# The first batch's states on VectorE, later loads, and the last tile's taps spread over two engines

### Which function is being tuned?

```python
for t in range(S):                                     # linear attention with a decaying state
    cur = einsum('bhd,bhe->bhde', u * k[t], v[t])
    y[t] = einsum('bhd,bhde->bhe', r[t], state + cur)
    state = w[t][..., None] * state + einsum('bhd,bhe->bhde', k[t], v[t])
x = y.transpose(0, 2, 1, 3).reshape(B, S, 384)
h = relu(x.T @ w_tok1) @ w_tok2                        # over the steps: 768 -> 256 -> 768
u = x + h.T
x = u + relu(u @ w_ch1) @ w_ch2                        # over the channels: 384 -> 1536 -> 384
gate = sigmoid(sum(conv_w[k] * x[t - 4 + k] for k in range(5)))
out = (gate * (x @ w_val)) @ w_out
```

### What was edited?

The states of super units 0 to 2 are made by VectorE at a new word R in the prologue, as one `scalar_tensor_tensor` a pair of heads and step; those of super units 3 and up stay on GpSimd. In the prologue T:0 stands ahead of L32:1, w:5 behind T:1, W:3 ahead of w:9. The loads of r, k and w of super unit 3 are issued when the program reaches L16:0. In the last tile ScalarE makes the first tap of two of three channel blocks ahead of the high parts, VectorE starts on each block as it is ready and makes the low parts among the taps, and the second fill takes 14 products in place of 22.

```diff
@@ -54,10 +54,11 @@
 
 
 
+
 PROLOGUE = """
     F:0 W:0 L2:0 L1:0 F:1 W:1 L4:0 w:0 F:2 L1:1 L2:1 L8:0 L4:1 w:1 W:2 L16:0 L8:1 L2:2 L16:1 w:2 L32:0 w:3 L4:2
-    L1:2 L8:2 w:4 L32:1 T:0 L16:2 D:0 w:5 L32:2 T:1 w:6 D:1 A:0 T:2 B:0 A:1 w:7 Z:0 F:3 B:1 w:8 D:2 L1:3 Z:1 P:0
-    A:2 w:9 W:3 B:2 Z:2 L2:3 w:10 P:1 L4:3 P:2 G1.0.0 G1.0.1
+    L1:2 L8:2 w:4 T:0 L32:1 L16:2 D:0 R:0 L32:2 T:1 w:5 w:6 D:1 R:1 A:0 T:2 B:0 A:1 w:7 Z:0 F:3 B:1 w:8 D:2 R:2
+    L1:3 Z:1 P:0 A:2 W:3 w:9 B:2 Z:2 L2:3 w:10 P:1 L4:3 P:2 G1.0.0 G1.0.1
 """
 FIRST = """
     L8:0 w:11 U.0.0 w:12 L16:0 F:1 C1.0.0 w:13 C1.0.1 w:14 L32:0 C2.0.0 w:15 C1.0.2 T:0 w:16 C2.0.1 C2.0.2 W:1
@@ -186,7 +187,7 @@
         INTO[(_n, _s)] = sum(copies(n, name) for n, name in INTO if landing(n) == landing(_n))
 
 
-KEEP = (12, 22)
+KEEP = (12, 14)
 
 LAST = (B - 1, TILES - 1)
 TOK1_CHUNKS = 2
@@ -339,7 +340,9 @@
 
         def states_until(s, q):
 
-            return STATES * (s // SUPERS) + QS * (s % SUPERS) + q
+            if s < SUPERS:
+                return PAIRS * (QS * s + q)
+            return STATES * (s // SUPERS - 1) + QS * (s % SUPERS) + q + PAIRS * STATES
 
         def chunks_of(s):
 
@@ -405,12 +408,14 @@
             load_weight(1)
             load_v(1)
             sp.dma_start(cw[:, :, :].rearrange("p d t -> p (d t)"), conv_d).then_inc(cw_in, 16)
-            load_rk(3)
             for kind, n, name in PROGRAM:
                 if kind == "weight" and n + 2 < NW:
                     load_weight(n + 2)
-                elif kind == "att" and name == "W" and (n == 1 or 3 <= n < NS - 1):
-                    load_w(max(n + 1, SUPERS))
+                elif kind == "att" and (n, name) == (0, "L16"):
+                    load_rk(SUPERS)
+                    load_w(SUPERS)
+                elif kind == "att" and name == "W" and SUPERS <= n < NS - 1:
+                    load_w(n + 1)
                 elif kind == "att" and name == "B":
                     if n == 1:
                         load_rk(4)
@@ -426,7 +431,7 @@
             def states(s):
 
                 first = QS * (s % SUPERS)
-                need(pool, y_done, 4 * (s - 1))
+                pool.wait_ge(y_done, 4 * (s - 1))
                 pool.wait_ge(decay_done[CH], s + 1)
                 pool.wait_ge(ds_sb, s + 1)
                 decay = decays(s, CH).rearrange("p (a q) -> p a q", q=QS)
@@ -438,11 +443,11 @@
                         pool.wait_ge(st_done, states_until(s, q))
                         nc.gpsimd.tensor_tensor(new, now, decay[:, :, q].unsqueeze(2).to_broadcast([RD, PAIRS, D]),
                                                 ALU.mult).then_inc(st_decayed, 1)
-                        pool.wait_ge(st_decayed, states_until(s, q) - s // SUPERS)
+                        pool.wait_ge(st_decayed, states_until(s, q) - states_until(SUPERS, 0) - s // SUPERS + 1)
                         nc.gpsimd.tensor_tensor(new, new, ds[0:RD, q], ALU.add).then_inc(st_done, 1)
 
             for kind, n, name in PROGRAM:
-                if kind == "att" and name == "D":
+                if kind == "att" and name == "D" and n >= SUPERS:
                     states(n)
 
         @block.scalar
@@ -520,6 +525,12 @@
                     if b:
                         act.wait_ge(mm_done, ring_filled(RING_USE[(b - 1, "U", i, 1)]))
                     copy(xs[:, HI, 2 * i:2 * i + 2, :], ps[:, bank:bank + 2, 0:DM]).then_inc(xh_done, 1)
+
+            def first_taps(dts):
+
+                for dt in range(dts.start, dts.stop):
+                    ins = nc.scalar.activation(gate3[:, dt, :], xf[:, dt, 0:TT], ACT.Copy, scale=cw[:, dt, 0:1])
+                return ins
 
             def dense(b, kind, j, g):
                 if kind == "G1":
@@ -544,18 +555,24 @@
                     if (b, j) != (0, 0):
                         before = (b, "O", j - 1, 1) if j else (b - 1, "O", TILES - 1, 1)
                         need(act, mm_done, ring_filled(RING_USE[before]))
+                    if (b, j) == LAST:
+                        act.wait_ge(x2_done, since(b, 2 * TILES, 2 * j + 1))
+                        for sc in range(2):
+                            act.wait_ge(out_dma[sc], since(b, TILES, j, times=16))
+                        for dt in range(2):
+                            first_taps(slice(dt, dt + 1)).then_inc(tap0_done, 1)
                     for n, part in enumerate(PARTS):
                         need(act, x2_done, since(b, 2 * TILES, 2 * j + n + 1))
                         copy(x2s[:, HI, part, :], xf[:, part, HALO:]).then_inc(x2_hi, 1)
-                elif kind == "tap" and g == 0:
+                    if (b, j) == LAST:
+                        first_taps(slice(2, DT)).then_inc(tap0_done, 1)
+                elif kind == "tap" and g == 0 and (b, j) != LAST:
                     if (b, j) == (0, 0):
                         act.wait_ge(cw_in, 16)
                         act.wait_ge(w_lo[0], (NW + 1) // 2)
                     for sc in range(2):
                         need(act, out_dma[sc], since(b, TILES, j, times=16))
-                    for dt in range(DT):
-                        ins = nc.scalar.activation(gate3[:, dt, :], xf[:, dt, 0:TT], ACT.Copy, scale=cw[:, dt, 0:1])
-                    ins.then_inc(tap0_done, 1)
+                    first_taps(slice(0, DT)).then_inc(tap0_done, 1)
                 elif kind == "gate":
                     need(act, tap_done, since(b, DVE_TAPS * TILES, DVE_TAPS * j + (8, 12)[g]))
                     nc.scalar.activation(gate3[:, PARTS[g], :], gate3[:, PARTS[g], :], ACT.Sigmoid)\
@@ -651,8 +668,27 @@
                 nc.vector.copy_predicated(out, may.unsqueeze(1).to_broadcast(list(out.shape)), src)\
                     .then_inc(into_done[landing(s)], 1)
 
+            def first_states(s):
+
+                need(dve, y_done, 4 * (s - 1))
+                dve.wait_ge(decay_done[CH], s + 1)
+                dve.wait_ge(ds_sb, s + 1)
+                decay = decays(s, CH).rearrange("p (a q) -> p a q", q=QS)
+                for q in range(chunks_of(s)):
+                    n = QS * s + q
+                    for p in range(PAIRS):
+                        now, new = st[0:RD, n % SLOTS, p], st[0:RD, (n + 1) % SLOTS, p]
+                        if n == 0:
+                            nc.vector.tensor_copy(new, ds[0:RD, q, p]).then_inc(st_done, 1)
+                        else:
+                            dve.wait_ge(st_done, states_until(s, q) - PAIRS + p + 1)
+                            nc.vector.scalar_tensor_tensor(new, now, decay[:, p, q:q + 1], ds[0:RD, q, p],
+                                                           ALU.mult, ALU.add).then_inc(st_done, 1)
+
             def att(s, name):
-                if name == "W":
+                if name == "R":
+                    first_states(s)
+                elif name == "W":
                     join_decays(s, 2)
                     carry(s, 1)
                     join_decays(s, 4)
@@ -682,6 +718,12 @@
 
             def relu_low(out, bank, hi):
                 return nc.vector.scalar_tensor_tensor(out, bank, 0.0, hi.bitcast(F32), ALU.max, ALU.subtract)
+
+            def low_part(b, j, n):
+
+                need(dve, x2_hi, since(b, 2 * TILES, 2 * j + n + 1))
+                nc.vector.tensor_tensor(x2s[:, LO, PARTS[n], :], xf[:, PARTS[n], HALO:],
+                                        x2s[:, HI, PARTS[n], :].bitcast(F32), ALU.subtract).then_inc(x2_lo, 1)
 
             def dense(b, kind, j, g):
                 if kind == "G1":
@@ -722,10 +764,9 @@
                     need(dve, c2_done, since(b, GROUPS * TILES, GROUPS * (j + 1)))
                     nc.vector.tensor_tensor(xf[:, 2, HALO:], ps[:, ACC + 1, 0:TT], xf[:, 2, HALO:], ALU.add)\
                         .then_inc(x2_done, 1)
-                    for n, part in enumerate(PARTS):
-                        need(dve, x2_hi, since(b, 2 * TILES, 2 * j + n + 1))
-                        nc.vector.tensor_tensor(x2s[:, LO, part, :], xf[:, part, HALO:],
-                                                x2s[:, HI, part, :].bitcast(F32), ALU.subtract).then_inc(x2_lo, 1)
+                    if (b, j) != LAST:
+                        for n in range(2):
+                            low_part(b, j, n)
                 elif kind == "tap":
                     if (b, j, g) == (0, 0, 1):
                         dve.wait_ge(cw_in, 16)
@@ -735,11 +776,15 @@
                     part, taps = PARTS[g > 2], (1, 2) if g % 2 else (3, 4)
                     n = DVE_TAPS * j + (0, 4, 8, 10)[g - 1]
                     for k, dt in [(k, dt) for k in taps for dt in range(part.start, part.stop)] if g else ():
+                        if k == 1 and (b, j) == LAST:
+                            dve.wait_ge(tap0_done, since(b, TILES, j + 1) + dt)
                         if k > 1:
                             need(dve, tap_done, since(b, DVE_TAPS * TILES, n if g > 2 else n - 1))
```

(2 more changed lines are left out.)

### What does the profiler show before the change?

One profiled execution on the slowest core, in us unless ns is written; L12 is line 12 of the kernel. 1 busy time (PEld: TensorE's weight loads), 2 busy tenths in 40 slices (PEclk: granted clock), 3 DMA queues, 4 the chain that ended last, 5 costly groups with the idle time before them and its releaser, 6 DMA issues.

```text
span 633.1 us, 22783 instructions
## 1 busy us (share of the span) xinstructions
PE 596.1 (94%) x10478; PEld 578.1 (91%) x10478; DVE 391.7 (62%) x628; ACT 218.0 (34%) x407; POOL 54.0 (9%) x88
## 2 busy tenths in 40 slices
PE   2588899999999999999999999999999999999997
PEld 2577889999999989999999999999999989999997
DVE  5797387785774784586584684586583362542616
ACT  3336636245134134125135135125133331322312
POOL 0003500300300200200300200200300200000000
PEclk9999699999999999999999999999999999999999
DMA  8912633211120030103111030103000000000000
GB/s 227 263 58 79 178 115 115 68 53 60 32 85 32 28 85 26 33 8 82 53 54 59 33 84 27 33 2 85 27 3 27 3 26 1 1 1 26 2 26 25
DMA packets 13327, 35.18 MB, mean 56 GB/s; under 512 B 1584, under 2 KB 7984, under 8 KB 11888
## 3 DMA queue, kind: packets, MB, share of 16 engines
q1 hardware_dynamic: 9776, 29.01, 16.3%
q10 hardware_dynamic: 3456, 4.72, 2.1%
HBM read 29.01 MB, written 4.72 MB: 53 GB/s over the span
## 4 chain that ended last, share of the span: by engine, by line
PE 83%; DVE 6%; issue 4%; ACT 3%; DMA 2%; POOL 1%; SPq 0%; DVEq 0%; ACTq 0%; POOLq 0%
PE ps L773 83%; DMA rk<-in_rk_dram 2%; DVE gate L740 2%; DVE rk L592 1%; POOL st L442 1%; POOL st L439 1%; ACT x2s L451 1%; DVE rk_next L592 1%; DVE at_next L651 0%; DVE gate L592 0%; DVE us L699 0%; DVE wp L592 0%; ACT gate L451 0%; DVE h L684 0%; ACT us L451 0%
## 5 line engine op out<-in xcount | busy, mean ns | idle before, releaser
L773 PE MATMUL ps<-us,ch 128*128 128x256 f32 x1296 | 165.6, 282 | 1.9 <-DVE us L699 1.4
L773 PE MATMUL ps<-hid,ch 128*128 128x256 f32 x1296 | 165.2, 282 | 0.0
L773 PEld LDWEIGHTS ps<-us,ch 128*128 128x128 f32 x1296 | 157.1, 188 | 4.1 <-DVE us L699 2.2
L773 PEld LDWEIGHTS ps<-hid,ch 128*128 128x128 f32 x1296 | 157.1, 188 | 1.0
L684 DVE SCALAR_TENSOR_TENSOR hid<-ps,hid 128x512 fp32r<-128x512 f32 x72 | 49.7, 691 | 152.6 <-ACT hid L541 152.2
L541 ACT ACTIVATE hid<-ps 128x512 fp32r<-128x512 f32 x72 | 42.8, 595 | 156.9 <-PE ps L773 156.9
L773 PE MATMUL ps<-rk 48*64 48x32 f32 (+1 forms) x2240 | 47.5, 243 | 18.4 <-DVE rk L592 12.1
L773 PEld LDWEIGHTS ps<-rk 48*64 48x64 f32 (+1 forms) x2240 | 44.1, 162 | 21.9 <-DMA ident<-in_ident_dram 11.4
L740 DVE SCALAR_TENSOR_TENSOR gate<-xf,cw,gate 128x256 f32<-128x256 f32 x144 | 62.1, 479 | 2.6 <-ACT gate L557 1.7
L592 DVE TENSOR_TENSOR rk<-rk,wp 112x1024 f32<-112x1024 f32 x35 | 43.6, 1245 | 11.6 <-PE ps L773 11.4
L439 POOL TENSOR_TENSOR st<-st,wp 112x192 f32<-112x192 f32 x40 | 24.9, 623 | 256.4 <-ACT ds L451 253.9
(11 more groups left out here) (84 smaller groups left out, 621.2 us busy)
## 6 DMA issues: line engine op xcount, KB each, us to landing
rk<-in_rk_dram SPq DMA_DIRECT2D x7, 896.0 KB, 6.7
w<-in_w_dram SPq DMA_DIRECT2D x12, 448.0 KB, 3.7
vs<-in_v_dram SPq DMA_DIRECT2D x12, 384.0 KB, 6.4
out_dram<-gate ACTq DMA_DIRECT2D x24, 192.0 KB, 1.9
rk_next<-in_rk_dram SPq DMA_DIRECT2D x5, 896.0 KB, 5.9
gate<-in_moe_w_ch_dram SPq DMA_DIRECT2D x6, 384.0 KB, 3.1
xf<-in_moe_w_ch_dram SPq DMA_DIRECT2D x6, 384.0 KB, 3.1
gate<-in_moe_w_tok_dram SPq DMA_DIRECT2D x2, 384.0 KB, 12.2
```

Of the source, the lines that this page charges most:

```text
L773: return nc.tensor.matmul(out, lhsT, rhs, start=start, stop=stop, skip_group_check=True, **kw)
```

### What were the times without the change?

| Stretch, us | PE busy | DVE busy | ACT busy | POOL busy | granted clock | DMA share | GB/s |
|---|---|---|---|---|---|---|---|
| 0 to 16 | 4.54 | 9.00 | 5.75 | 0.20 | 1.00 | 0.90 | 228 |
| 16 to 32 | 8.95 | 12.26 | 5.62 | 0 | 1.00 | 0.99 | 259 |
| 32 to 47 | 11.89 | 14.70 | 5.86 | 0 | 1.00 | 0.18 | 53 |
| 47 to 70 | 18.41 | 13.31 | 15.80 | 10.55 | 0.90 | 0.33 | 93 |
| 70 to 92 | 20.34 | 14.89 | 8.10 | 3.50 | 0.80 | 0.60 | 174 |
| 92 to 160 | 67.83 | 50.26 | 30.34 | 5.31 | 1.00 | 0.24 | 70 |
| 590 to 634 | 39.30 | 19.71 | 10.63 | 0 | 1.00 | 0.05 | 19 |

### What did the forecast say?

TensorE is busy nearly all the time from about 92 us, so gains must come from the prologue or last tile: 634.3 - 2.0 (prologue) - 1.5 (load) - 0.7 (last tile) = 630.1; predicted 630.0 us, range 626.5 to 632.5.

### Faster or slower?

The kernel needs nearly the same time, 0.4% less.

The changed kernel took 633.01 us, median of 20 runs (629.23 to 635.72), beside 634.4 us for the kernel before in 20 runs (633.04 to 638.48). The ratio is 0.996, 95% interval 0.9944 to 0.9976: 2.5 us faster, 1.5 to 3.6. Times in this case spread widely, and the ratio is surer than a difference of medians. The forecast started from 634.33 us; that times the ratio is 631.8 us (630.8 to 632.8), to be set beside the forecast of 630.0 and its range of 626.5 to 632.5. The bare median of 633.01 us lies above that range. The profiled execution took 632.04 us; its span is 630.2 us, 2.9 us under the one before. Single spans are used here for what happens in them, not for the gain.

The account below looks back on a forecast made before the run.

Parts of the forecast that it names:

- 2 us from the prologue: Prologue: states on VectorE and turned keys moved ahead; 2 us taken, less than the sum, since VectorE gets extra work.
- how VectorE was priced: Prologue: from rows of 0.17 and 0.20 us, a super unit's 12 to 16 operations cost about 3 us, mostly in gaps.
- The strongest case against it: Prologue: VectorE stays the limit, 44 operations (8 us) queue ahead of weights and levels; 636 us; slower was given 0.03.
- a removed wait of 1.67 us: Prologue: TensorE idles 1.67 us for GpSimd's state recurrence before super unit 1's output products, which start at 68.46.
- 0.8 us for the turned keys' earlier place: Prologue: keys ahead of one level and one weight split bring next products forward 0.8 us, estimated from a 0.83 us split.
- 1.5 us from the later load: First burst: moving the fourth rk load (0.9 MB, 3.5 us) to a DMA share of 0.18 gains 1.5 us.
- TensorE's waits of 2.71 and 3.89 us: Early prologue: TensorE stands still with no releaser, DMA share 0.99; most likely waiting for its instructions behind data.
- the last tile, 0.7 us forecast: Last tile: VectorE taps begin at about 619.3 instead of 621.05, less 1.0 us of low parts: 0.7 us left.
- the clock: From 70 to 92 us: granted clock of 0.80 could come back with less idling, or fall elsewhere; no size given.

### Why was the prediction right in its direction and too large in its sum?

The kernel became 2.5 us faster (ratio 0.996, 0.9944 to 0.9976); 4.3 were forecast, to 630.0 us from 634.33. By the ratio it is 631.8 us, inside the forecast range, whose upper end was 632.5. The main cause of the gain is the first batch's state recurrence on VectorE together with the new order of the prologue: these alone, on the kernel before, gave a ratio of 0.9967 (0.9943 to 0.999), 2.1 us. That they gain is shown; by what they gain is shown only in part.

**Right: 2 us from the prologue (2.1 measured, 0.6 to 3.6), and how VectorE was priced.** From operations of 0.17 and 0.20 us on neighbouring shapes the prediction took about 3 us for a super unit's states; 16 took 2.96 us and 12 took 2.24. The strongest case against it, VectorE as the limit with 8 more us of work in its queue, did not come about: VectorE was busy 16.86 of 23 us from 47 to 70, up from 13.31, and TensorE's busy time there rose too.

**Right in sum, wrong in how it is made up.** The prediction took 2 us, a little less than the sum of a removed wait of 1.67 us and 0.8 us for the turned keys' earlier place, as if each could be had alone. With the states on VectorE and the old order the ratio was 0.9997 (0.9974 to 1.002), with the new order and the states on GpSimd 1.0005 (0.9979 to 1.0031), both with the moved loads and the new last tile. Neither has a measurable gain by itself. The traces correct both terms. The turned keys' place brought super unit 1's first state products (D:1) forward by 0.3 us: counted from the 897th product, just ahead of the change of order, they start after 12.9 us in place of 13.2. And the wait of 1.67 us belongs to some executions only. It was there in the trace before and in the one with the last tile alone (1.66), where TensorE's pace had already doubled once by 59 us. It was 0.23 us with the loads alone, where TensorE kept its slow pace until 80.6 us, and absent with the new order and GpSimd, slow until 74.8 us, where the chain shows up one super unit later as 0.56 us. So the sum came out near the measured 2.1 us partly by luck. Why neither half gains alone is not settled; a pace that doubles later is a rival that nothing here excludes.

**The step that failed: 1.5 us from the later load.** The prediction read TensorE's waits of 2.71 and 3.89 us as waits for instructions behind data. The runs bear that out: loading the same 0.9 MB twice, early and late, brought back the wait of 3.89 us and kept one of 2.94 us at the later place, and cost 0.5%. It then took the new place as free, since the DMA share from 32 to 47 us was 0.18. It was not free, for TensorE fetches its next instructions there as well. Moving the loads alone shortened two waits by 2.2 us and lengthened or made two others by 2.5 us; the ratio was 0.9998 (0.9977 to 1.0019). With everything changed but the loads it was 0.9954 (0.9933 to 0.9975). The term was worth nothing, and that is most of the 1.8 us by which the forecast was too large.

**Right but small: the last tile, 0.7 us forecast.** From the addition into `xf` to the last copy the traces have 12.07 us before and 11.50 after, 0.57 us, and 11.51 with this part alone, whose ratio of 0.9989 (0.9967 to 1.0012) agrees without proving it. With the fill back at 22 products this stretch took 11.93 us, so 0.4 of the 0.57 us hang on the shorter fill. It is no gain of its own, as far as the trace before tells, where the output products waited 0.71 us for ScalarE after the fill: it lets the earlier taps through.

**Left unpriced: the clock.** The prediction named it, for 70 to 92 us, and put no number on it. The changed kernel was profiled twice, with spans of 630.2 and 633.1 us. From 64 to 69 us the granted clock was 1.00 in one and 0.50 in the other, and TensorE made 187 and 128 products. Together with the instruction waits (2.67 and 4.03 us for the same one) this makes single executions differ by as much as the whole change is worth. Three traces with the very same prologue, the changed kernel's, reach the 2001st product at 85.4, 86.9 and 90.8 us, where the kernel before took 90.4. The table of the profile before, with a granted clock of 1.00 up to 47 us, misled here too: no clock was recorded before 58.4 us, and the products ran at the pace of 1.2 GHz (32 of them in 1.11 us, 0.68 at 2.4 GHz). How much of the median's gain is clock was not separated.

### What carries over to other kernels?

A transfer moved out of a full stretch is only a gain if nothing that fetches instructions crosses the new place: look at where TensorE's waits without a releaser fall, not at the DMA share of a 15 us stretch. When a chain is taken off the path and another operation is reordered beside it, measure each alone before crediting either, since the two may work only together; and before a wait of one trace becomes a term of the sum, look whether other executions have it. And where two executions of one kernel differ by 3 us, take ratios over many runs, and use a single trace only for sequences that are the same in each.

### What did the runs show of the hardware?

TensorE's waits for instructions come at fixed counts, every 127 products (each a weight load and a matmul, 254 records beside the few others), in every kernel measured, and last from nothing to 4.03 us. What is being loaded matters, for the wait behind 349 products was 3.89 to 3.90 us in the five traces with super unit 3's 0.9 MB in the first burst, 1.42 to 2.79 us in the eight without it, and 0.06 us in the one with 0.8 MB less still. The Trainium skill, "Advanced Engine Details and Errata", section ISA Cache, gives 16 KB or 256 instructions for a line, with which the spacing and the 82 packets of 16 KB agree. The Trainium skill's page "Runtime: NRT & Kernel Launch", section Instruction fetch mechanics, calls the cost of crossing such a block mostly hidden. The traces agree where little is loaded: from 92 to 160 us, at a DMA share of 0.24, the kernel before has no such wait of over 0.2 us. They do not in the full stretches: 3.89 us were waited in the first burst (DMA share 0.99) and 2.67 us behind a load of 1.3 MB. Nor do quiet queues always spare the wait: one of 1.22 us stands at 222.50 us of the kernel before, where the DMA share of 215 to 223 us is 0.02. There too the packet starts 2.43 us ahead of the wait's end, much as in the full burst (2.56 us for the wait of 3.89), so what the loads lengthen lies before the packet's start.

The granted clock of the first 50 us reads 1.00 throughout, yet 64 products of 48x32 take 1.93 us there, at 11.46 us of the kernel before, and 1.10 us at 79.23 us of the changed one. The clock records of the fourteen traces begin only at 54.8 to 80.6 us, and in the trace with the new order and GpSimd the pace of 32 equal products goes from 1.11 to 0.68 us across that time (74.8 us). Before the first record a granted clock of 1.00 is no reading: TensorE, at work from 10 to 12 us on, ran at the pace of 1.2 GHz for the first 55 to 81 us, and when this ends differs by 9 us between executions of one prologue (54.8, 58.9 and 63.4 us).
